# A second MLP in plain float32: two column tiles of 64 tokens in place of split operands

**Profiler page.** How to read it: one execution, slowest core, us unless ns; L and a number is a source line. 1 busy time by engine, 2 the same in 40 slices (tenths; PEclk the granted TensorE clock), 3 DMA queues, 4 the chain that set the end, 5 groups by cost and what they waited for, 6 DMA issues and landing times.

```text
span 742.6 us, 12743 instructions
## 1 busy us (share of the span) xinstructions
PE 732.0 (99%) x4790; PEld 670.0 (90%) x4790; DVE 346.2 (47%) x782; ACT 289.8 (39%) x639; POOL 220.7 (30%) x192
## 2 busy tenths in 40 slices
PE   9979999999999999999999999999999999999998
PEld 7868988898889999999999999999988888888886
DVE  4627666766672213302212122124566565665653
ACT  5328787778783222312212223124223322222321
POOL 4935999999960693000000000000000000000000
PEclk9999999999999999999999999999999999999999
DMA  8699678777730256000000000004100000000001
GB/s 254 192 224 275 163 190 210 174 189 191 188 102 1 81 183 246 2 1 0 0 0 0 0 0 0 0 1 147 80 15 14 28 17 26 28 14 28 14 29 43
DMA packets 27787, 62.21 MB, mean 84 GB/s; under 512 B 5360, under 2 KB 13552, under 8 KB 27248
## 3 DMA queue, kind: packets, MB, share of 16 engines
q1 hardware_dynamic: 27760, 61.86, 29.7%
HBM read 45.38 MB, written 11.75 MB: 77 GB/s over the span
## 4 chain that ended last, share of the span: by engine, by line
PE 91%; DMA 3%; ACT 2%; POOL 1%; SPq 1%; issue 1%; DVE 1%; DVEq 0%; ACTq 0%; POOLq 0%
PE ps L699 27%; PE ps L762 13%; PE ps L817 13%; PE ps L791 13%; PE ps L624 6%; PE ps L656 5%; PE ps L598 3%; PE ps L599 2%; PE ps L800 2%; DMA kraw<-kT 1%; PE ps L669 1%; ACT prob L875 1%; PE ps L549 1%; PE ps L607 1%; PE ps L606 1%; PE ps L677 1%
## 5 line engine op out<-in xcount | busy, mean ns | idle before, releaser
L523 POOL TENSOR_TENSOR st<-st,mhalf 128x1 f32<-128x1 f32 x18 | 9.9, 551 | 433.0 <-DVE st L1205 433.0
L699 PE MATMUL ps<-x_hi,wa_hi 128*128 128x384 f32 x384 | 128.7, 335 | 0.4 <-issue 0.4
L699 PE MATMUL ps<-x_hi,wa_lo 128*128 128x384 f32 x384 | 128.3, 334 | 0.0
L699 PE MATMUL ps<-x_lo,wa_hi 128*128 128x384 f32 x384 | 128.3, 334 | 0.0
L1127 DVE TENSOR_TENSOR ab<-a_sb,ps 128x384 f32<-128x384 f32 x48 | 26.6, 554 | 189.6 <-ACT a_sb L908 189.6
L875 ACT ACTIVATE prob<-prob,nmax 128x128 f32<-128x128 f32 (+2 forms) x144 | 82.8, 576 | 30.5 <-DVE nmax L1092 30.4
L699 PEld LDWEIGHTS ps<-x_hi,wa_hi 128*128 128x128 f32 x384 | 72.1, 188 | 0.7 <-issue 0.7
L908 ACT ACTIVATE a_sb<-ps 128x384 f32<-128x384 f32 x48 | 23.6, 492 | 124.9 <-PE ps L699 124.9
L699 PEld LDWEIGHTS ps<-x_lo,wa_hi 128*128 128x128 f32 x384 | 72.1, 188 | 0.0
L699 PEld LDWEIGHTS ps<-x_hi,wa_lo 128*128 128x128 f32 x384 | 72.1, 188 | 0.0
L762 PE MATMUL ps<-ab_hi,wo_lo 128*128 128x384 f32 x192 | 64.2, 334 | 0.0
(11 more groups left out here) (132 smaller groups left out, 1466.4 us busy)
## 6 DMA issues: line engine op xcount, KB each, us to landing
qraw<-qT SPq DMA_DIRECT2D x32, 288.0 KB, 4.3
kraw<-kT SPq DMA_DIRECT2D x32, 288.0 KB, 4.5
kb<-kst SPq DMA_DIRECT2D x16, 288.0 KB
out<-osb SPq DMA_DIRECT2D x18, 256.0 KB, 2.0
vv<-v_main SPq DMA_DIRECT2D x16, 256.0 KB, 4.6
raw<-w SPq DMA_DIRECT2D x8, 512.0 KB, 5.4
gw_dram<-gw_split SPq DMA_DIRECT2D x4, 1024.0 KB, 4.8
w_two<-w3T SPq DMA_DIRECT2D x5, 512.0 KB, 4.6
```

The lines of the kernel that those rows point to most:

```text
L699: mm = e.matmul(o, x[:, f, ws], y[:, k, :], start=(k == 0 and t == 0), stop=(k == KT - 1 and t == 2))
```

**Timings so far.**

| what | value |
|---|---|
| time, median of 3 runs (lowest, highest) | 744.47 us (742.93, 745.34) |
| profiled execution: its own time, its span | 744.44 us, 742.6 us |
| granted TensorE clock, mean | 0.997 of full speed |
| TensorE matmuls, busy | 732.0 us, 99% of the span |
| TensorE weight loads, busy | 670.0 us, 90% |
| VectorE, ScalarE, GpSimd, busy | 346.2, 289.8, 220.7 us |
| first product L791: 3 groups of 144 matmuls, 128x512 | 56.1, 56.1, 56.1 us busy, 390, 390, 389 ns each |
| second product L817: 3 groups of 144 matmuls, 128x512 | 57.5, 56.1, 56.1 us busy, 399, 390, 389 ns each |
| transposes L800: 144, 128x128 | 18.6 us busy, 272 ns each |
| values L656: 640 records, 128x128; L669: 320 records, 128x64 | 42.0 us, 278 ns each; 12.0 us, 222 ns each |

**Computes.**

```python
def _moe2_ref(x, w_in, w_out, g_ln):        # x 2304x512, w_in 512x1024, w_out 1024x512
    h = x @ w_in
    h_max = np.max(h, axis=-1, keepdims=True)
    e = np.exp(h - h_max)
    sm = e / (np.sum(e, axis=-1, keepdims=True) + 1e-09)
    solu = h * sm
    mu = np.mean(solu, axis=-1, keepdims=True)
    var = np.mean((solu - mu) ** 2, axis=-1, keepdims=True)
    ln = (solu - mu) / np.sqrt(var + 1e-06) * g_ln
    return (ln @ w_out).astype(np.float32)
```

**Modification.** Both products of the second MLP take y, z and the weights in plain float32. A block that was three matmuls on 128 stationary columns is now two matmuls on 64 stationary columns each, written to the lower and the upper 64 partitions of the result. The splits of y, z and the two weights go; y and z transposed are copied by ScalarE alone, VectorE scales the second weights by the gains in place. The weights are held once, in memory that the first MLP used. TensorE takes the first row tile's h before the last output products of the first MLP, and the second's after the first of them.

```diff
             def h_rows(n):
-                e.wait_ge(ylo_ready, n + 1)
+                e.wait_ge(y_ready, n + 1)
                 since(e, solu_ready, n)
                 for k in range(KT):
-                    e.wait_ge(wilo_ready, k + 1)
+                    if isinstance(n, int) and n == 0:
+                        e.wait_ge(wi_loaded[k], 16)
                     for half in range(2):
                         cols = slice(512 * half, 512 * half + 512)
-                        for t, (x, y) in enumerate(((y_hi, wb_hi), (y_hi, wb_lo), (y_lo, wb_hi))):
-                            mm = e.matmul(ps[:, half, :], x[:, k, :], y[:, k, cols],
-                                          start=(k == 0 and t == 0), stop=(k == KT - 1 and t == 2))
+                        for c in range(2):
+                            mm = e.matmul(ps[64 * c:64 * c + 64, half, :], y[:, k, 64 * c:64 * c + 64],
+                                          wi[:, k, cols], start=(k == 0), stop=(k == KT - 1))
                 mm.then_inc(h_ready, 1)
...
             def out_rows(n, fs=range(FT), buf=0, halves=False):
...
-                    for t, (x, y) in enumerate(((hi, wb_hi), (hi, wb_lo), (lo, wb_hi))):
-                        mm = e.matmul(ps[:, 4 + buf, :], x[:, f, :], y[:, NWI + f // 2, ws],
-                                      start=(f == 0 and t == 0), stop=(f == FT - 1 and t == 2))
+                    for c in range(2):
+                        h = slice(64 * c, 64 * c + 64)
+                        mm = e.matmul(ps[h, 4 + buf, :], zT[buf][:, f, h], gw[:, f // 2, ws],
+                                      start=(f == 0), stop=(f == FT - 1))
...
-            for m in range(KT):
+            e.wait_ge(ab_ready, FT * TILES - 1)
+            h_rows(0)
+            mlp1_out(TILES - 1, 0)
+            h_rows(1)
+            for m in range(1, KT):
                 mlp1_out(TILES - 1, m)
-                if m == 1:
-                    e.wait_ge(ab_ready, FT * TILES)
-                if m == 1 or m == 2:
-                    h_rows(m - 1)
             z_turn(0)
...
-            def y_split(n):
+            def y_copy(n):
                 since(e, h_ready, n)
-                e.activation(y_hi[:, :, :], xcols(n * P, P), ACT.Copy).then_inc(yhi_ready, 1)
+                e.activation(y[:, :, :], xcols(n * P, P), ACT.Copy).then_inc(y_ready, 1)
...
             e.wait_ge(x2_ready, KT * (TILES - 1))
-            y_split(0)
-            for c in range(NWI):
-                split_wi(c)
-            for m in range(KT - 2):
+            y_copy(0)
+            y_copy(1)
+            rows_exp(0)
+            mlp1_out(TILES - 1, 0)
+            y_copy(2)
+            rows_exp(1)
+            for m in range(1, KT):
                 mlp1_out(TILES - 1, m)
...
-            def y_split(n):
-                e.wait_ge(yhi_ready, n + 1)
-                e.tensor_tensor(y_lo[:, :, :], xcols(n * P, P), y_hi[:, :, :].bitcast(f32), ALU.subtract)\
-                    .then_inc(ylo_ready, 1)
...
-            def zt_lo(n, half=None, buf=0):
-                e.wait_ge(zthi_ready, n + 1 + (half or 0))
...
```

More of the change, by code:

```diff
@@ L123, in attention_mlp @@
             wa_lo = sb(ph, "wa_lo", [P, NWA, CHUNK], f32r)
-        wb_hi = sb(ctx, "wb_hi", [P, NWI + NWG, CHUNK], f32r)
-        wb_lo = sb(ctx, "wb_lo", [P, NWI + NWG, CHUNK], f32r)
+        with ExitStack() as ph:
+            gw = sb(ph, "gw", [P, NWG, CHUNK])
+            ex = sb(ph, "ex", [P, F])
+            solu = sb(ph, "solu", [P, F])
+            z = sb(ph, "z", [P, F])
+            y = sb(ph, "y", [P, KT, P])
+            zT = [sb(ph, f"zT{i}", [P, FT, P]) for i in range(2)]
+            osb = sb(ph, "osb", [P, DM])
+            hneg = sb(ph, "hneg", [P, 1])
+            hsum = sb(ph, "hsum", [P, 1])
+            bst = sb(ph, "bst", [P, 2, 6])
+            st = sb(ph, "st", [P, 8])
+        sb(ctx, "weights", [P, 2 * NWA, CHUNK])
         with ExitStack() as ph:
@@ L162, in attention_mlp @@
             wo_lo = sb(ph, "wo_lo", [P, NWO, CHUNK], f32r)
[L163 to L182, removed]
+            wi = sb(ph, "wi", [P, NWI, CHUNK])
         s_loaded = sem("s_loaded")
@@ L207, in attention_mlp @@
         raw_loaded = sems("raw_loaded", RAWS)
-        gw_scaled, whi_ready, wlo_ready = sem("gw_scaled"), sem("whi_ready"), sem("wlo_ready")
+        whi_ready, wlo_ready = sem("whi_ready"), sem("wlo_ready")
         gw_stored, gw_loaded = sems("gw_stored", 2), sems("gw_loaded", NWG)
-        wi_loaded, wihi_ready, wilo_ready = sems("wi_loaded", NWI), sem("wihi_ready"), sem("wilo_ready")
+        wi_loaded = sems("wi_loaded", NWI)
         xhi_ready, xlo_ready = sem("xhi_ready"), sem("xlo_ready")
@@ L214, in attention_mlp @@
         x2_mm, x2_ready = sem("x2_mm"), sem("x2_ready")
-        yhi_ready, ylo_ready, h_ready = sem("yhi_ready"), sem("ylo_ready"), sem("h_ready")
+        y_ready, h_ready = sem("y_ready"), sem("h_ready")
         hneg_ready, e_ready, solu_ready = sem("hneg_ready"), sem("e_ready"), sem("solu_ready")
         ln_step, var_ready, std_ready = sem("ln_step"), sem("var_ready"), sem("std_ready")
-        z_ready, zt_mm, zthi_ready, ztlo_ready = sem("z_ready"), sem("zt_mm"), sem("zthi_ready"), sem("ztlo_ready")
+        z_ready, zt_mm, zt_ready = sem("z_ready"), sem("zt_mm"), sem("zt_ready")
         out_mm, out_copied, stored = sem("out_mm"), sem("out_copied"), sem("stored")
@@ L362, in store_gw @@
                 e.wait_ge(wlo_ready, NWA + NWO + m + 1)
[L363 to L367, removed]
+                e.dma_start(gw_dram[m], raw[:, m % RAWS, :]).then_inc(gw_stored[m % 2], 16)
+            e.wait_ge(x_ready, PAIRS)
             for m in range(NWG):
+                if m >= RAWS:
+                    e.wait_ge(gw_stored[m % 2], 16 * (m // 2))
                 load_raw(NWA + NWO + m)
-                if m > 0:
+                if m % 2 == 1:
                     store_gw(m - 1)
-            store_gw(NWG - 1)
+                    store_gw(m)
+            for c in range(NWI):
+                e.dma_start(wi[:, c, :], w_in[c * P:(c + 1) * P, :]).then_inc(wi_loaded[c], 16)
             for par in range(2):
                 e.wait_ge(gw_stored[par], 16 * (NWG // 2))
-            for c in range(NWI):
-                e.dma_start(wi_raw[:, c, :], w_in[c * P:(c + 1) * P, :]).then_inc(wi_loaded[c], 16)
             e.wait_ge(ab_mm, FT * TILES)
             for m in range(NWG):
-                load_gw(m)
+                e.dma_start(gw[:, m, :], gw_dram[m]).then_inc(gw_loaded[m], 16)
             with e.Fori(0, ROWS) as n:
@@ L466, in _, with split_wo @@
             prep(0, 0, 0)
-            def split_w(n):
+            def split_wo(n):
                 e.wait_ge(raw_loaded[n % RAWS], 16 * (n // RAWS + 1))
                 r = raw[:, n % RAWS:n % RAWS + 1, :]
[L472 to L481, removed]
+                hi, lo = wo_hi[:, n - NWA:n - NWA + 1, :], wo_lo[:, n - NWA:n - NWA + 1, :]
                 e.tensor_scalar(hi, r, 1.0, 1.0, ALU.mult, ALU.mult).then_inc(whi_ready, 1)
@@ L484, in split_w, with scale_gw @@
                 e.tensor_tensor(lo, r, hi.bitcast(f32), ALU.subtract).then_inc(wlo_ready, 1)
+            def scale_gw(m):
+                n = NWA + NWO + m
+                e.wait_ge(raw_loaded[n % RAWS], 16 * (n // RAWS + 1))
+                halves = raw[:, n % RAWS, :].rearrange("p (h n) -> p h n", h=2)
+                gains = g_sb[:, 2 * m:2 * m + 2, :].broadcast_to([P, 2, CHUNK // 2])
+                e.tensor_tensor(halves, halves, gains, ALU.mult).then_inc(wlo_ready, 1)
             def split_half(h):
@@ L514, in _ @@
             for n in range(NWA, NWA + NWO):
-                split_w(n)
+                split_wo(n)
             e.wait_ge(g_loaded, 16)
-            for n in range(NWA + NWO, NCH):
-                split_w(n)
+            for m in range(NWG):
+                scale_gw(m)
             def root(n):
@@ L797, in z_turn @@
                 e.wait_ge(z_ready, n + 1 + (half or 0))
-                since(e, ztlo_ready, n)
+                since(e, zt_ready, n)
                 for f in range(FT) if half is None else range(4 * half, 4 * half + 4):
@@ L804, in out_rows @@
             def out_rows(n, fs=range(FT), buf=0, halves=False):
-                hi, lo = zT_hi[buf], zT_lo[buf]
                 if fs[0] == 0:
-                    e.wait_ge(ztlo_ready, n + 1)
+                    e.wait_ge(zt_ready, n + 1)
                     if buf == 0:
@@ L811, in out_rows @@
                     if halves and f == FT // 2:
-                        e.wait_ge(ztlo_ready, n + 2)
+                        e.wait_ge(zt_ready, n + 2)
                     if f % 2 == 0:
-                        e.wait_ge(gw_loaded[f // 2], 32)
+                        e.wait_ge(gw_loaded[f // 2], 16)
                     ws = slice(512 * (f % 2), 512 * (f % 2) + 512)
-                    for t, (x, y) in enumerate(((hi, wb_hi), (hi, wb_lo), (lo, wb_hi))):
```

(45 more changed lines are left out.)

**Estimate beforehand.** The prediction took TensorE to bound the part that changes. It added 50 us for the products, 2.4 for the wait and 2.5 for changes of array shape to 744.5 us, giving 799.5 us, range 792 to 811.

**Effect.** The edit cost 8.4% of the run time.

The changed kernel takes 807.16 us (median of 3 runs, 804.25 to 808.3), against 744.47 us before. The ratio is 1.0837, with a 95% interval of 1.0784 to 1.0891: slower by 62.7 us. The profiled execution took 807.16 us with a span of 805.4 us.

What follows compares the result with a forecast made beforehand.

Steps and rivals of the forecast that it cites:

- The products were to cost 50 us more: Second MLP's two products: a block takes 0.858 us instead of 0.684, over 18 row tiles x 16 blocks, 50 us more.
- The other side: Second MLP's products: two column tiles stream wholly at once, a pair takes 0.43 us, kernel near 676 us; faster 0.03.
- The splits that fall away: Splits on ScalarE and VectorE: off the path, so dropping them returns nothing.
- The wait for the copy of y: Behind the last hidden matmul: the first product needs ScalarE's copy of y, about 2.4 us of idle TensorE.
- Changing between column tiles and full array: Around the second MLP's transposes: changing the array's shape costs up to 0.2 us a tile, say 2.5 us in all.

**Why the prediction was right, and which terms were off.**

The main cause of the 62.7 us is the number format, not the tiling. A block (128 stationary columns by 512 moving ones) took 5.45/24 x 3 = 0.68 us as three float32r matmuls and takes 6.87/8 = 0.86 us in plain float32. With each block as one matmul on the full array and the order of before put back, but left in plain float32, the second MLP still took 50.9 us longer than before. This and the stretches below are measured in the traces, from the end of the last hidden matmul of the first MLP to the end of the last product.

*The products were to cost 50 us more.* The forecast took the spacing of records (a record is one matmul in the trace; a plain float32 matmul gives two) from the attention's own column-tiled float32 matmuls of 128 and 64 columns and scaled it to 512 columns: 0.215 us a record, 0.858 us a pair of matmuls. Measured were 6.87/32 = 0.2147 us and 0.859 us, and 50.9 us in all. Scaling was sound because the spacing had doubled with the columns in the rows it came from, 0.028 us at 64 and 0.054 us at 128: there was no fixed cost to be seen in it. The Trainium skill ("FP8 and Floating Point Precision", TensorE Precision Notes) says that true FP32 takes four passes through the array. The trace agrees: a full-array block of 512 columns takes 0.859 us, 3.8 times the 0.227 us of one float32r matmul of 512 columns. Float32r matmuls of 384 columns stand 0.173 us apart, so 128 columns add 0.054 us, and 512 columns 0.216 us without what is fixed; 0.859 us are four times that.

*The other side: the tiles might stream wholly at once, and a block take 0.43 us.* They do run at once, but this was already in the spacing. A record of 512 columns takes 0.43 us on its own, two tiles do two of them in that time, and a matmul on 64 stationary columns needs as many records as one on 128. With one matmul on the full array each product took the same 6.87 us from half the records. With the tiles one after the other instead of alternating, the first product took 12.07 us. Two half-width tiles only make good what the cutting costs.

*The splits that fall away were to return nothing.* Right: VectorE's busy time fell from 346.2 to 309.5 us, and the chain through the second MLP stayed on TensorE.

*The wait for the copy of y was to cost 2.4 us.* TensorE stood still for 2.28 us (512.53 to 514.81). What the forecast left out is the clock behind the gap. The granted clock was 1.00 before it, then 0.66, 0.50 and 0.50 of full speed in the windows from 514.8 to 518 us, though TensorE was busy again; 0.50 is the 1.2 GHz level. The first row tile's product took 8.79 us. With the old order put back alone the gap was gone, the clock 1.00, that product took 7.02 us and the stretch was 4.1 us shorter. So in this execution the term was 4.1 instead of 2.4 us. The 1.8 us of it that are the clock's do not come each time: with one tile after the other the same gap stood ahead of the first row tile, and the clock stayed at 1.00. Why it fell in one execution and not in the other is not shown.

*Changing between column tiles and full array was to cost up to 0.2 us a tile, 2.5 us in all.* This is the term that was most off: one change was counted where there are two. The passage of the attention that it came from gave 1.47 - 1.31 = 0.16 us for one change, and that size was about right: measured were 0.15 us. But a row tile changes twice, into the transposes and out of them, 0.30 us together. With the full array alone both went, and the stretch was 5.8 us shorter; 5.2 of these are the changes around the transposes, the rest those at the end of the first MLP. The Trainium skill ("TensorEngine Tiling (Array Packing)", Tiling Modes, Key Properties) says that a change of the tiling mode drains TensorE. The trace agrees: the transposes' first weight load waits 0.81 us, instead of 0.24 us in the full array, and starts only when the product ahead of it is all but over.

The sum of the forecast, 55 us, became 50.9 + 5.8 + 4.1 = 60.8 us of the 60.9 us in this stretch; the last 1.8 us of the 62.7 lie ahead of it, in stages whose TensorE work the change leaves alone and whose length varied by 5 us between profiled executions. So the likeliest value, 799.5 us, was 7.7 us short, mainly by the changes and the clock, and the range up to 811 us held it.

**What to carry to other kernels.**

Before replacing split products by plain float32, find plain float32 matmuls in the kernel's own trace and compare the time that all records of one block take, by their spacing, with three times that of a float32r matmul; here 0.86 us stood against 0.68 us a block, and the trace of before said so. Cutting a full stationary block into two column tiles gained nothing here, and cost 0.15 us at each change of shape where full-array work stood in between; count both changes, in and out. When an order of work is changed, look for the gap that it opens on TensorE, and allow for a lower clock behind the gap: here 1.8 us on top of 2.3.

**What was not expected of the hardware.**

Two column tiles of one product overlap only where records of both stand close together in the order: when one tile's 16 records were followed by the other's 16, only about four of the 16 ran side by side (12.07 us, where strict alternation takes 6.87 us).

In the changed kernel an idle time of 2.28 us was followed by a lower granted clock that lasted until between 518 and 519 us, some 4 us into work that filled the engine: the clock was still 1.00 in the gap itself and fell after the matmuls had begun again. Of three profiled executions with such a gap at this place, two showed it, and in the third the clock stayed at 1.00.
